# Guard and reciprocals off GpSimd, a longer lag for the value products, weight splits at other times

**Profiler page.** The page is one execution under the profiler, slowest core; times in us unless marked ns, Lnnn a source line. Parts: engine busy times, 40 slices in busy tenths (PEclk is TensorE's granted clock), DMA queues, the critical chain, the costliest instruction groups (busy, mean ns, idle before and its releaser), DMA issues.

```text
span 583.1 us, 9234 instructions
## 1 busy us (share of the span) xinstructions
PE 550.9 (94%) x3200; PEld 518.3 (89%) x3200; DVE 363.1 (62%) x593; ACT 332.8 (57%) x682; POOL 268.7 (46%) x255
## 2 busy tenths in 40 slices
PE   2899999999999999979989999999999999999997
PEld 1698999989899899959988999999988999889996
DVE  3588888888888888988977354355013564034440
ACT  2799999989899899866427454444102412224112
POOL 3737687887888783448980000000599270000000
PEclk9999999999999999999999999999999999999999
DMA  7989776766666654215000000000510000200002
GB/s 189 305 192 278 167 150 151 149 135 150 150 150 149 150 123 110 32 25 172 1 1 1 0 0 0 0 0 1 190 73 1 0 1 20 90 1 0 1 18 92
DMA packets 34216, 49.79 MB, mean 85 GB/s; under 512 B 16000, under 2 KB 18432, under 8 KB 34176
## 3 DMA queue, kind: packets, MB, share of 16 engines
q1 hardware_dynamic: 33504, 48.37, 33.1%
q10 hardware_dynamic: 672, 0.92, 0.6%
HBM read 24.06 MB, written 3.19 MB: 47 GB/s over the span
## 4 chain that ended last, share of the span: by engine, by line
PE 72%; DVE 10%; ACT 9%; issue 5%; DMA 2%; ACTq 0%; DVEq 0%; SPq 0%
PE st L602 22%; PE turn L602 14%; PE turn L559 8%; PE st L548 8%; PE o_ps L574 7%; PE o_ps L602 5%; PE m_ps L602 5%; ACT prob L716 4%; PE m_ps L527 3%; DVE turned_lo L883 2%; DVE xm_lo L910 2%; ACT turned_hi L723 2%; DVE shifted L905 2%; DVE k_lo L950 1%; DVE wa_hi L900 1%
## 5 line engine op out<-in xcount | busy, mean ns | idle before, releaser
L877 DVE TENSOR_REDUCE row_min<-st 128x1 f32<-128x768 f32 x96 | 91.4, 953 | 27.2 <-PE st L548 26.8
L883 DVE TENSOR_TENSOR turned_lo<-turn,turned_hi 128x384 fp32r<-128x384 f32 x192 | 97.7, 550 | 9.2 <-ACT turned_hi L723 8.9
L723 ACT ACTIVATE turned_hi<-turn 128x384 fp32r<-128x384 f32 x192 | 84.1, 489 | 17.2 <-PE turn L559 15.1
L716 ACT ACTIVATE prob<-st,row_min 128x768 f32<-128x768 f32 x96 | 86.9, 905 | 9.1 <-DVE row_min L877 8.3
L559 PE MATMUL turn<-ident,prob 128*128 128x128 f32 x576 | 81.4, 276 | 4.6 <-DVE turned_lo L883 4.4
L559 PEld LDWEIGHTS turn<-ident,prob 128*128 128x128 f32 x576 | 65.9, 141 | 15.9 <-issue 10.4
L574 PE MATMUL o_ps<-turned_hi,v_pair 128*128 128x384 f32 x192 | 73.2, 381 | 3.5 <-DVE o_sb L892 2.8
L455 POOL TENSOR_SCALAR x_hi<-x_t 128x384 fp32r<-128x384 f32 x16 | 9.2, 577 | 121.6 <-PE st L602 109.4
L574 PE MATMUL o_ps<-turned_lo,v_pair 128*128 128x384 f32 x192 | 64.5, 336 | 0.0
L548 PE MATMUL st<-xk,xq 128*128 128x384 f32 x192 | 50.2, 342 | 4.2 <-DMA yk<-part_lo 3.0
L548 PE MATMUL st<-yk,yq 128*128 128x384 f32 x192 | 49.5, 338 | 0.0
(11 more groups left out here) (217 smaller groups left out, 1401.9 us busy)
## 6 DMA issues: line engine op xcount, KB each, us to landing
raw<-in_q_t SPq DMA_DIRECT2D x16, 192.0 KB, 4.4
raw<-in_k_t SPq DMA_DIRECT2D x16, 192.0 KB, 4.7
xk<-part_hi SPq DMA_DIRECT2D x16, 192.0 KB
xq<-part_hi SPq DMA_DIRECT2D x16, 192.0 KB
yq<-part_lo SPq DMA_DIRECT2D x16, 192.0 KB
v_raw<-in_v SPq DMA_DIRECT2D x16, 192.0 KB, 4.7
o_moved<-o_sb SPq DMA_DIRECT2D x16, 192.0 KB
recip_b<-recip_rows SPq DMA_DIRECT2D x16, 192.0 KB, 4.7
```

The costliest lines, as they stand in the source:

```text
L716: act.activation(prob[:, g % T, :].rearrange("p (c k) -> p c k", c=2), st[g % 2][:, :, 0:HALF], ACT.Exp, scale=-1.0, bias=row_min[:, t:t + ...
L723: act.activation(turned_hi[:, u % 3, n * HALF:(n + 1) * HALF], turn[n][:, 0:HALF], ACT.Copy).then_inc(hi_done, 1)
L877: dve.tensor_reduce(row_min[:, g % T:g % T + 1], st[g % 2][:, :, 0:HALF], AX_XY, ALU.min).then_inc(min_done, 1)
L883: dve.tensor_tensor(turned_lo[:, u % 3, cols], turn[n][:, 0:HALF], turned_hi[:, u % 3, cols].bitcast(F32), ALU.subtract).then_inc(lo_done, 1)
```

**Old kernel.**

| | before |
|---|---|
| time, median of 3 | 584.99 us (582.57 to 588.06) |
| profiled execution: its time / its span | 584.9 us / 583.1 us |
| PE busy | 550.9 us (94%) |
| DVE busy | 363.1 us (62%) |
| ACT busy | 332.8 us (57%) |
| POOL busy | 268.7 us (46%) |
| granted TensorE clock | full in all of the span |

**Task.**

```
B, H, S, D = 2, 8, 768, 64            # attention; 6 hash bits
mask   = bucket(q @ proj)[:, None] == bucket(k @ proj)[None, :]
scores = where(mask, q @ k.T / sqrt(D), -1e9)
attn   = exp(scores - max);  attn = attn / (sum(attn) + 1e-9)
x      = (attn @ v) with the heads side by side            # (2, 768, 512)
# channel mixing
xk, xr = mu_k * x + (1 - mu_k) * x_prev,  mu_r * x + (1 - mu_r) * x_prev
x2     = sigmoid(xr @ w_r) * (relu(xk @ w_k) ** 2 @ w_v)
# spatial gating
h = relu(x2 @ w_in); u, v = halves of h; v_n = normalise(v)
out = (u * (w_spatial @ v_n + b_spatial)) @ w_out
```

**Patch.** GpSimd's two operations per head on the 128x6 sums (add the guard, raise to the power -1) become one ScalarE activation with a bias in a head's second step and one VectorE reciprocal in its third. The value products run two steps behind the turn instead of one, with rings of four buffers instead of three. The buffers are laid out anew, so that w_v's upper part lies over buffers that come free before attention ends: GpSimd now splits w_v's eight pieces three, three and two at a time in its last three rounds of heads. The split of w_in waits until the first mixing pass has ended.

```diff
-TO_VALUES = 5
+TO_VALUES = 6
+RING = 4
...
-            def reciprocals(h):
-
-                pool.wait_ge(exp_done, T * (h + 1))
-                need(pool, recips_stored, 16 * (h - 1))
-                pool.tensor_scalar(sums_eps[:, :], sums[:, h % 2, :], SOFTMAX_EPS, 1.0, ALU.add, ALU.mult).then_inc(eps_added, 1)
-                pool.wait_ge(eps_added, h + 1)
-                pool.tensor_tensor(recips[:, h % 2, :], sums_eps[:, :], minus_one[:, :], ALU.pow).then_inc(recips_done, 1)
-                pool.wait_ge(recips_done, h + 1)
...
+            def value_weights(c):
+
+                split(wv_hi[:, c, :], wv_lo[:, c, :], wv_raw[:, c, :], wv_split, 2 * c)
...
-                if 1 <= h <= n_heads:
-                    reciprocals(h - 1)
                 if h >= 2:
                     scale_output(h - 2)
                 if 0 <= h - FIRST_WEIGHTS < WEIGHT_PARTS:
                     weight_columns(h - FIRST_WEIGHTS)
...
-            pool.wait_ge(wv_loaded, 16)
-            pool.wait_ge(pv_done, TILES)
-            for c in range(FT):
-                split(wv_hi[:, c, :], wv_lo[:, c, :], wv_raw[:, c, :], wv_split, 2 * c)
+                if h == n_heads - 2:
+                    pool.wait_ge(wv_loaded, 16)
+                    for c in range(0, 3):
+                        value_weights(c)
+                if h == n_heads - 1:
+                    pool.wait_ge(st_ready, T * h + 1)
+                    for c in range(3, 6):
+                        value_weights(c)
+                if h == n_heads:
+                    pool.wait_ge(turn_ready, 2 * PAIRS * (2 * n_heads - 1))
+                    for c in range(6, FT):
+                        value_weights(c)
+
             pool.wait_ge(wi_loaded, 16)
+            pool.wait_ge(group_ready, MIX_GROUPS)
...
+            def guarded_sums(h):
+
+                act.wait_ge(exp_done, T * (h + 1))
+                need(act, recips_done, h)
+                act.activation(sums_eps[:, :], sums[:, h % 2, :], ACT.Identity, bias=sum_guard[:, 0:1]).then_inc(eps_added, 1)
+
             def upper(u, n):
 
                 act.wait_ge(turn_ready, 2 * u + n + 1)
-                need(act, pv_done, u - 2)
-                act.activation(turned_hi[:, u % 3, n * HALF:(n + 1) * HALF], turn[n][:, 0:HALF], ACT.Copy).then_inc(hi_done, 1)
+                need(act, pv_done, u - RING + 1)
+                act.activation(turned_hi[:, u % RING, n * HALF:(n + 1) * HALF], turn[n][:, 0:HALF], ACT.Copy).then_inc(hi_done, 1)
...
+                if t == 1 and 1 <= h <= n_heads:
+                    guarded_sums(h - 1)
...
+            def reciprocals(h):
+
+                need(dve, recips_stored, 16 * (h - 1))
+                dve.wait_ge(eps_added, h + 1)
+                dve.reciprocal(recips[:, h % 2, :], sums_eps[:, :]).then_inc(recips_done, 1)
...
+                if t == 2 and 1 <= h <= n_heads:
+                    reciprocals(h - 1)
```

More of the change, by code:

```diff
@@ L81, in build @@
         minus_half = kept("minus_half", [P, T], F32)
-        minus_one = kept("minus_one", [P, T], F32)
+        sum_guard = kept("sum_guard", [P, 1], F32)
         first_weights = kept.at
@@ L105, in build @@
         after_inputs = xm_zone.at
+        part_lo = nc.alloc_sbuf_tensor_at("part_lo", [P, 2, S], F32R, offset=after_inputs)
         mix = Arena(after_inputs, end)
@@ L119, in build @@
         at = Arena(phase, xm_at)
-        raw = at("raw", [P, 2, S], F32)
         o_sb = at("o_sb", [P, 2, S], F32)
@@ L124, in build @@
         v_raw = at("v_raw", [P, 2, T, D], F32)
-        v_pair = [at("v_pair0", [P, T, P], F32R)]
+        v_pair = [at(f"v_pair{n}", [P, T, P], F32R) for n in range(3)]
         bits = [at(f"bits{n}", [P, HALF], BF16, 2) for n in range(2)]
@@ L143, in build @@
         at = Arena(shared, end)
+        raw = at("raw", [P, 2, S], F32)
         part_hi = at("part_hi", [P, 2, S], F32R)
-        part_lo = at("part_lo", [P, 2, S], F32R)
-        v_pair += [at(f"v_pair{n}", [P, T, P], F32R) for n in range(1, 3)]
         prob = at("prob", [P, T, S], F32)
-        turned_hi = at("turned_hi", [P, 3, S], F32R)
-        turned_lo = at("turned_lo", [P, 3, S], F32R)
+        turned_hi = at("turned_hi", [P, RING, S], F32R)
+        turned_lo = at("turned_lo", [P, RING, S], F32R)
         x2 = Arena(xm_at, after_inputs)
@@ L429, in weight_columns, with split @@
                 pool.wait_ge(wa_split, w + 1)
+            def split(hi, lo, raw, done, count):
+                pool.tensor_scalar(hi, raw, 1.0, 1.0, ALU.mult, ALU.mult).then_inc(done, 1)
+                pool.wait_ge(done, count + 1)
+                pool.tensor_tensor(lo, raw, hi.bitcast(F32), ALU.subtract).then_inc(done, 1)
+                pool.wait_ge(done, count + 2)
+            def value_weights(c):
+                split(wv_hi[:, c, :], wv_lo[:, c, :], wv_raw[:, c, :], wv_split, 2 * c)
             pool.wait_ge(set_up, SET_UP)
@@ L573, in values @@
                     for rhs, first, last in ((turned_hi, i == 0 and n == 0, False), (turned_lo, False, i == PAIRS - 1 and n == 1)):
-                        mm = pe.matmul(o_ps[:, 0:HALF], v_pair[h % 3][:, 2 * i + n, :], rhs[:, u % 3, cols], start=first, stop=last)
+                        mm = pe.matmul(o_ps[:, 0:HALF], v_pair[h % 3][:, 2 * i + n, :], rhs[:, u % RING, cols], start=first, stop=last)
                 mm.then_inc(pv_done, 1)
@@ L854, in _ @@
             done_setup(dve.memset(minus_half[:, :], -0.5))
-            done_setup(dve.memset(minus_one[:, :], -1.0))
+            done_setup(dve.memset(sum_guard[:, :], SOFTMAX_EPS))
             assert n_set[0] == SET_UP, n_set[0]
@@ L882, in lower @@
                 dve.wait_ge(hi_done, 2 * u + n + 1)
-                dve.tensor_tensor(turned_lo[:, u % 3, cols], turn[n][:, 0:HALF],
-                                  turned_hi[:, u % 3, cols].bitcast(F32), ALU.subtract).then_inc(lo_done, 1)
+                dve.tensor_tensor(turned_lo[:, u % RING, cols], turn[n][:, 0:HALF],
+                                  turned_hi[:, u % RING, cols].bitcast(F32), ALU.subtract).then_inc(lo_done, 1)
             def evacuate(g):
```

**Estimate beforehand.** TensorE was taken to bound the kernel, busy 551 of 583 us at full clock, so only its waits could be won. Sum: 585.0 - 3 + 1.5 + 1 = 584.5, stated as 584.0 us; range 577 to 589.5 us.

**Effect.** Run time went up by 0.51%.

| | before | after |
|---|---|---|
| time, median of 20 runs | 585.38 us (582.57 to 588.08) | 588.23 us (586.75 to 590.81) |
| profiled execution: its time / its span | 584.9 / 583.1 us | 586.8 / 585.0 us |
| PE busy | 550.9 us (94%) | 553.9 us (95%) |
| DVE busy | 363.1 us (62%) | 357.5 us (61%) |
| ACT busy | 332.8 us (57%) | 338.0 us (58%) |

The ratio of the times is 1.0051, 95% interval 1.0037 to 1.0065. GpSimd lost 27 us of work, ScalarE got 5 us more, and TensorE is busy 3 us longer with the same 3,200 products.

What follows compares the result with a forecast made beforehand.

Steps and rivals of the forecast that it cites:

- The late w_in split: Start of second mixing pass: with w_in split behind the first pass, TensorE's 1.5 and 1.2 us waits shrink; about -3 us.
- the guard and reciprocals moved off GpSimd: Attention heads: two operations cost ScalarE and VectorE at most 0.3 us per head, a fifth reaching TensorE; 1 us slower.
- the longer lag of the value products: Attention's turns: saves hardly anything, since each turn already waits for the lower part of the pair before it; no term.
- The early w_v split: Last two w_v pieces run at about 255 to 260 us beside the first mixing inputs; about 1.5 us lost.
- within 1%: Whole kernel: time within 1% of the kernel before, chance 0.65; faster by over 1% 0.2, slower 0.15.
- its strongest to the slower side: Small ScalarE operations delay codes TensorE awaits in 15 heads, w_v's pieces cost full 5 us: 590 us; over 1% slower 0.15.
- the wait of 2.8 us for the last evacuation: Turn into mixing: 2.8 us wait for the output's evacuation stays, one step later, or goes into the last pair's lower part.

**Why the prediction was wrong: two costs of half a per cent each, one sized at a third, one at nothing.**

The forecast was 584.0 us from 585.0, a shade faster (its terms add up to 584.5; the other 0.5 us has no term); measured were 588.23 against 585.38 us, ratio 1.0051 (1.0037 to 1.0065). The cause is the sum of three parts. The late w_in split gains 0.62%, the guard and reciprocals moved off GpSimd cost 0.52%, and the longer lag of the value products costs 0.44%; the first was measured as the only change to the kernel before, the other two by adding each to it (with the rings and the new layout), each cost uncertain by some 0.27%. The early w_v split shows no effect beyond the uncertainty. That the time stayed within 1%, as the forecast thought likeliest, comes from a gain of 3.6 us against costs of 5.6.

- **The late split of w_in, taken at -3 us: right.** As the only change to the kernel before it gave 581.90 us, ratio 0.9938 (0.9916 to 0.996), -3.6 us. TensorE's waits of 1.5 and 1.2 us at the start of the second pass disappeared, because VectorE's lower parts of its input (the second of the two fp32r parts of each value) took 0.55 us instead of 1.40 us. The slower squares went into the second pass, up to 2.75 us for one lower part, and nothing waited.

- **Guard and reciprocal, taken at 1 us: the wrong size.** The forecast let a fifth of at most 0.3 us per head reach TensorE, and gave no reason for the fifth. Measured against the kernel with the late w_in split alone, the move costs 0.52%, 3.0 us. The guard took 0.31 us by itself, as much as the forecast gave both operations, and it stands in a chain on ScalarE: an upper part (the first fp32r part of a turned tile), an exponential, key codes, the next upper part, the next exponential, query codes, and for those TensorE already waited in all 15 heads. The chain grew from 4.14 to 4.33 us, and an undisturbed head from 14.58 to 14.77 us: 0.19 us in every head, nearly two thirds of the guard, and 2.9 us in 15 heads. With the guard on VectorE such heads were back at 14.58 us (that kernel as a whole was slower, 590.88 us, because the addition took up to 1.32 us there and held up the output's evacuation). The forecast had even named this way, as its strongest to the slower side, and gave it too little. The share of an engine's busy time says nothing about an operation put into a chain that another engine waits for at its end.

- **The longer lag, taken as neither gain nor loss: the step that failed.** The value products run two steps behind the turn instead of one. The argument that this gains nothing was right: each turn waits for the lower part ahead of the value product anyway, and undisturbed heads were equally long with either lag. That the wait of 2.8 us for the last evacuation would stay, or go into the last pair's lower part, was right too. What was overlooked is the cost: added to the late w_in split the lag took 0.44%, 2.6 us; taken out of the whole change it gave back 2.3 us.

  In the kernel with the late w_in split alone TensorE has one long wait at the end of attention, 2.8 us, for an evacuation that stands behind the slow lower part of one of channel mixing's first inputs (2.15 us, beside GpSimd's scaling of head 14's output). With the lag a turned pair's lower part stands behind the slow one (2.17 us, beside GpSimd's sum for that output), and the last head's evacuation behind three of these inputs instead of two: two waits, 1.9 and 1.5 us, with six turns between them. TensorE then had only 1.5 us of work between 255 and 260 us, and its clock went to half until about 265 us: 17 products in 5 us, some 0.32 us from one to the next instead of 0.17. The Trainium skill, TensorE: Matmul & The Clock Gate (Part 1: The HAM clock gate), says that the array's clock is gated by how busy the engine has lately been; the trace of this kernel agrees, with 0.50 granted behind the idle stretch and 1.00 in the kernel without the lag.

  On the way from the last row minimum to the second mixing pass, 2.1 us longer with the lag, the clock is the cost and not the waits: TensorE was idle for 4.0 us of it instead of 5.2, and the clock stood at half for 6.8 us, at which the 18 products up to full clock took 5.9 us instead of some 3.1 (an estimate from 0.17 us each). Two of the three pairs of kernels that differ by the lag show the same in their profiles; in the third, the whole change with and without it, the clock fell in both, and the way was longer without (58.5 us against 57.4). The mean clock of all executions was lower with the lag in all three (0.9928 against 0.9967, 0.9940 against 0.9962, 0.9939 against 0.9952), which over 585 us is an estimated 2.3, 1.3 and 0.8 us. What else there is to the 2.6 us stays open.

- **The early w_v split, taken at +1.5 us: not to be seen.** With the w_v pieces put back behind attention the time was 587.31 us, ratio 1.0043 against 1.0051 for the whole change: 0.5 us, give or take 1.4. Between the two kernels with the shorter lag (1.0011 with the early split, 0.9990 without) it is 1.2 us, give or take 1.5; so a cost of 1.5 us is not excluded. The way to the first mixing product was as long without the early pieces, 15.7 us against 15.6. In the changed kernel the last two pieces, forecast at 255 to 260 us, ran at 263.5 to 268.1 us; the three before them ran beside the first mixing inputs, whose operations there took 0.96 to 1.30 us instead of 0.55 to 0.62. The slowest, 2.15 us, stood beside GpSimd's work on head 14's output, and the kernel without the early pieces has one just as slow.

- **Sum of the measured terms:** -3.6 + 3.0 + 2.6 and, from 1.0043 to 1.0051, 0.5 for w_v make +2.5 us; measured are +2.9 us.

The 0.18 us of VectorE's reciprocal is harmless by its length, but it comes at the end of a head's third step, where GpSimd made it as soon as the sums were there. With the move and the late w_in split alone, the scaling of head 14 started 9.0 us behind the last row minimum instead of 6.0 us, waiting for the reciprocals to return from memory.

**What to carry to other kernels.**

Before an operation is moved to an engine, follow the chain it is put into to its end: if the bottleneck engine waits there in every round, most of the operation can be paid for each time (here nearly two thirds), whatever its engine's busy share. A longer lag that leaves the undisturbed rounds as they are can still be paid for once, where the pipeline drains and the next stage needs the same engines; look there at what comes one step later, and at the granted clock behind it. And test the parts of a bundle singly: here one added line was worth 0.6%, and the rest of the change gave more than that back.

**What the hardware showed unexpectedly.**

A tiny VectorE operation can take eight times its length. In the kernel with the guard on VectorE, the addition on 128x6 elements took 0.16 us at least and 1.32 us at most; the reciprocal on the same shape took 0.19 us all 16 times, and lower parts that read from PSUM averaged 550 ns in both kernels. Lower parts with both inputs in SBUF took 0.55 us by themselves and up to 2.75 us beside GpSimd's work. The Trainium skill, GPSIMD Engine Reference (1. Specifications), says that GpSimd's SBUF interfaces are shared with VectorE, and that instructions in a two-port mode or with two SBUF inputs contend. The lower parts of this trace agree (0.55 against 2.15 and 2.75 us), and the addition's spread fits the first kind, though no run varied its mode.
